# The first product of each expert by Strassen's algorithm, over pairs of token blocks, with the expert stage in groups of 256 inner units

**Profiler page.** One profiled execution on the slowest core, in us unless ns is written; L12 is line 12 of the kernel. 1 busy time (PEld: TensorE's weight loads), 2 busy tenths in 40 slices (PEclk: granted clock), 3 DMA queues, 4 the chain that ended last, 5 costly groups with the idle time before them and its releaser, 6 DMA issues.

```text
span 1239.7 us, 16388 instructions
## 1 busy us (share of the span) xinstructions
PE 1210.4 (98%) x6400; PEld 1119.4 (90%) x6400; DVE 392.4 (32%) x584; ACT 225.8 (18%) x411; POOL 183.5 (15%) x101
## 2 busy tenths in 40 slices
PE   7788999999999999999999999999999999999998
PEld 5676899999999999999999989989999999999997
DVE  5987432121121222222222222222222222222222
ACT  4436522121121111111111101101111111111110
POOL 2334700000000280040021013004004004000000
PEclk9899999999999999999999999999999999999999
DMA  9686210000000020010001001002001001000011
GB/s 255 141 170 138 79 52 1 1 0 0 0 0 0 17 102 18 0 55 14 1 29 39 0 0 68 0 0 68 0 0 68 0 0 34 0 0 0 34 48 70
DMA packets 49542, 46.48 MB, mean 37 GB/s; under 512 B 22640, under 2 KB 36976, under 8 KB 49520
## 3 DMA queue, kind: packets, MB, share of 16 engines
q1 hardware_dynamic: 49520, 46.18, 13.8%
HBM read 41.46 MB, written 4.72 MB: 37 GB/s over the span
## 4 chain that ended last, share of the span: by engine, by line
PE 92%; DMA 3%; DVE 2%; ACT 1%; issue 1%; SPq 0%; DVEq 0%; ACTq 0%
PE b_w L821 9%; PE b_w L822 9%; PE b_w L823 9%; PE b_kv L822 8%; PE b_kv L823 8%; PE b_kv L821 8%; PE b_ring L823 5%; PE b_ring L821 5%; PE b_ring L822 5%; PE b_w3t L821 4%; PE b_w3t L823 4%; PE b_w3t L822 4%; PE b_kmax L823 4%; PE b_kmax L821 4%; PE b_kmax L822 4%; DMA kb<-in_k 2%
## 5 line engine op out<-in xcount | busy, mean ns | idle before, releaser
L823 PE MATMUL b_kv<-u,hT 128*128 128x512 f32 x384 | 150.2, 391 | 0.0
L822 PE MATMUL b_kv<-u,hT 128*128 128x512 f32 x384 | 150.1, 391 | 0.0
L821 PE MATMUL b_kv<-u,hT 128*128 128x512 f32 x384 | 149.3, 389 | 0.0
L310 POOL TENSOR_SCALAR u<-stage 128x1024 fp32r<-128x1024 f32 x32 | 33.7, 1054 | 775.2 <-PE b_ring L823 502.3
L799 DVE SCALAR_TENSOR_TENSOR acc<-b_kv,pn,acc 128x512 f32 (+1 forms) x96 | 72.1, 751 | 188.1 <-PE b_kv L823 188.1
L821 PE MATMUL b_w<-xy_hi,u 128*128 (+1 forms) x384 | 128.3, 334 | 0.0
L822 PE MATMUL b_w<-xy_lo,u 128*128 (+1 forms) x384 | 128.3, 334 | 0.0
L823 PE MATMUL b_w<-xy_hi,u 128*128 (+1 forms) x384 | 128.3, 334 | 0.0
L539 ACT ACTIVATE hT<-b_w3t 128x384 fp32r<-128x384 f32 x48 | 23.6, 492 | 454.1 <-PE b_w3t L823 454.1
L789 DVE SCALAR_TENSOR_TENSOR hT<-b_w,hT 128x384 fp32r<-128x384 f32 x96 | 53.5, 557 | 146.2 <-ACT hT L539 146.2
L823 PEld LDWEIGHTS b_kv<-u,hT 128*128 128x128 f32 x384 | 72.1, 188 | 15.1
(11 more groups left out here) (125 smaller groups left out, 2340.3 us busy)
## 6 DMA issues: line engine op xcount, KB each, us to landing
stage<-in_moe_w SPq DMA_DIRECT2D x40, 512.0 KB, 3.4
qb<-in_q SPq DMA_DIRECT2D x4, 1152.0 KB, 9.9
kb<-in_k SPq DMA_DIRECT2D x4, 1152.0 KB, 10.4
vb<-in_v SPq DMA_DIRECT2D x32, 144.0 KB, 4.0
out<-acc SPq DMA_DIRECT2D x18, 256.0 KB, 2.0
stage<-in_moe_w SPq DMA_DIRECT2D x16, 256.0 KB, 3.2
wraw<-in_moe_w_out SPq DMA_DIRECT2D x4, 512.0 KB, 7.0
pr<-in_moe_domain_probs SPq DMA_DIRECT2D x1, 36.0 KB, 4.6
```

The costliest lines, as they stand in the source:

```text
L310: nc.gpsimd.tensor_scalar(hi, stage[:, slot, :], 1.0, 0.0, ALU.mult, ALU.add).then_inc(weights_hi, 1)
L821: nc.tensor.matmul(ps, w_hi_, x_hi_, start=start, stop=False)
L822: nc.tensor.matmul(ps, w_hi_, x_lo_, start=False, stop=False)
L823: return nc.tensor.matmul(ps, w_lo_, x_hi_, start=False, stop=stop)
```

**Old kernel.**

- median of 3 runs: 1241.54 us
- span of the profiled execution: 1239.7 us
- TensorE matmuls (PE): 1210.4 us busy (98%), 6400 instructions
- TensorE weight loads (PEld): 1119.4 us busy (90%)
- VectorE (DVE): 392.4 us busy (32%)
- ScalarE (ACT): 225.8 us busy (18%)
- GpSimd (POOL): 183.5 us busy (15%)
- 600 to 700 us, in the expert stage: PE 100.00, PEld 91.37, DVE 27.38, ACT 11.81, POOL 13.74 us; 510 matmuls; granted clock 1.00
- chain that ended last: PE 92%, DMA 3%, DVE 2%, ACT 1%

**Reference program.**

```python
# attention part: q, k, v are [4, 8, 576, 64]
q_s = softmax(q, axis=-1); k_s = softmax(k, axis=seq)
kv = einsum('bhsd,bhse->bhde', k_s, v)
x = einsum('bhsd,bhde->bhse', q_s, kv)        # -> [2304, 512]
# gated MLP: w1, w2 [512, 1024], w3 [1024, 1024], w_out [1024, 512]
a = x @ w1; b = x @ w2
x = (a * b @ w3) @ w_out                      # [2304, 512]
# experts: N, D, E, F = 2304, 512, 4, 1024
p = domain_probs / (domain_probs.sum(-1, keepdims=True) + 1e-09)
out = np.zeros((N, D))
for e in range(E):
    h = np.maximum(x @ w1[e], 0.0)
    out += p[:, e:e + 1] * (h @ w2[e])
```

**Patch.** The first weights and the activations of two neighbouring blocks (768 tokens) are cut into 2 by 2 blocks: 256 of the 512 input features, 128 of 256 inner units, 384 tokens. One unit of work is a group of 256 inner units with one pair of blocks; there are 16 groups and 3 pairs, so 48 units, in place of 48 of 512 inner units with one block. `product` makes one of the seven block products, 2 contraction tiles times 3 matmuls of 384 columns, in place of eight. Their sums are formed in this way:

- GpSimd makes four sums of weight blocks for each group and splits all seven forms into one buffer, each after its last use by the group before.
- Four sums of activation blocks per pair (T1 to T4) are made once, during and just after the last block of the gated MLP, and stay in SBUF.
- In PSUM, products accumulate onto earlier ones. ScalarE copies three intermediate values of a bank to SBUF (`snapshot`), and VectorE adds them to another bank (`c11_part`, `c12_part`, `c22_part`).

`project` of a unit has 6 token tiles of 2 contraction tiles each in place of 3 of 4, and its second weights lie in one buffer. `acc` is first written by a scaled copy, with no memset. The expert weights are given to the kernel in another order in memory, contiguous by group.

```diff
     NT = N // P
-    HALF = F // 2
-    HC = HALF // P
-    UNITS = 2 * E
+    GW = 2 * P
+    GPE = F // GW
+    NG = E * GPE
+    NPB = NB // 2
+    NU = NG * NPB
+    PAIR_TILES = 2 * TT
     EPS = 1e-9
     QT_ITEMS = 2 * PAIRS
...
+        O0 = TT
+        X_BANK, Y_BANK, Z_BANK, W_BANK, O_BANK = (bank[0], bank[1]), bank[2], bank[3], bank[4], (bank[5], bank[6], bank[7])
+        A11, A12, S4, A22, S1, S2, S3 = range(7)
+        B11, B12, B21, B22 = range(4)
+        T1, T2, T3, T4 = range(4, 8)
+        def activation_form(pb, form):
+            if form == T1:
+                return xy[HI][:, 2 * pb + 1, 0:2, :], xy[LO][:, 2 * pb + 1, 0:2, :]
+            if form >= T2:
+                return tx[pb][:, form - T2, HI], tx[pb][:, form - T2, LO]
+            half, k = form % 2, 2 * (form // 2)
+            return xy[HI][:, 2 * pb + half, k:k + 2, :], xy[LO][:, 2 * pb + half, k:k + 2, :]
+        def raw_form(pb, form):
+            if form == T1:
+                return xy_lo_raw[:, 2 * pb + 1, 0:2, :]
+            return tx_raw[pb][:, form - T2, LO]
+        def spare(pb, form):
+            return tx_raw[pb][:, form - T2, HI]
...
+            sp.wait_ge(late_split, 1)
+            sp.dma_start(stage[:, 0, :], exp_w1[0]).then_inc(u1_in, 16)
+            sp.wait_ge(late_split, 2)
+            sp.dma_start(stage[:, 1, :], exp_w2[0]).then_inc(u2_in, 16)
+            with sp.Fori(1, NG) as gi:
+                sp.wait_ge(form_ready[A22], gi)
+                sp.dma_start(stage[:, 0, :], exp_w1[gi]).then_inc(u1_in, 16)
+                sp.wait_ge(u2_ready, gi)
+                sp.dma_start(stage[:, 1, :], exp_w2[gi]).then_inc(u2_in, 16)
...
+            def weight_sums(g):
+                pool.wait_ge(u1_in, (g + 1) * 16)
+                nc.gpsimd.tensor_tensor(sums[:, 0], rA21, rA22, ALU.add).then_inc(pool_sum, 1)
+                nc.gpsimd.tensor_tensor(sums[:, 2], rA11, rA21, ALU.subtract).then_inc(pool_sum, 1)
+                pool.wait_ge(pool_sum, g * 4 + 2)
+                nc.gpsimd.tensor_tensor(sums[:, 1], sums[:, 0], rA11, ALU.subtract).then_inc(pool_sum, 1)
+                pool.wait_ge(pool_sum, g * 4 + 3)
+                nc.gpsimd.tensor_tensor(sums[:, 3], rA12, sums[:, 1], ALU.subtract).then_inc(pool_sum, 1)
+                pool.wait_ge(pool_sum, g * 4 + 4)
+            def weight_form(g, form, nth):
+                of = sums[:, SUM_OF[form]] if form in SUM_OF else (rA11, rA12, None, rA22)[(A11, A12, None, A22).index(form)]
+                nc.gpsimd.tensor_scalar(uf[:, form, HI], of, 1.0, 0.0, ALU.mult, ALU.add).then_inc(pool_hi, 1)
+                pool.wait_ge(pool_hi, g * 7 + nth)
+                nc.gpsimd.tensor_tensor(uf[:, form, LO], of, uf[:, form, HI].bitcast(F32), ALU.subtract).then_inc(form_ready[form], 1)
+            def u2_rows(g):
+                pool.wait_ge(u2_in, (g + 1) * 16)
+                nc.gpsimd.tensor_scalar(u2[:, HI].rearrange("p c n -> p (c n)"), stage[:, 1, :], 1.0, 0.0,
+                                        ALU.mult, ALU.add).then_inc(pool_u2, 1)
+                pool.wait_ge(pool_u2, g + 1)
+                nc.gpsimd.tensor_tensor(u2[:, LO].rearrange("p c n -> p (c n)"), stage[:, 1, :],
+                                        u2[:, HI].rearrange("p c n -> p (c n)").bitcast(F32),
+                                        ALU.subtract).then_inc(u2_ready, 1)
+            USERS = ((A11, 0), (S2, 5), (A12, 1), (S1, 4), (S3, 6), (A22, 3), (S4, 2))
+            weight_sums(0)
+            pool.wait_ge(ab_ready, (NB - 1) * KF + 2)
+            for nth, (form, _) in enumerate(USERS):
+                weight_form(0, form, nth + 1)
+            u2_rows(0)
+            last = NPB - 1
+            b21_hi, b21_lo = activation_form(last, B21)
+            pool.wait_ge(y_ready, NB * KD)
+            nc.gpsimd.tensor_tensor(spare(last, T4), b21_hi.bitcast(F32), b21_lo.bitcast(F32), ALU.add).then_inc(t4_last, 1)
+            pool.wait_ge(t4_last, 1)
+            pool.wait_ge(t_raw, 4 * last + 2)
+            nc.gpsimd.tensor_tensor(raw_form(last, T4), spare(last, T4), raw_form(last, T2), ALU.subtract).then_inc(t4_last, 1)
+            for gi in range(1, NG):
+                weight_sums(gi)
+                for nth, (form, _) in enumerate(USERS):
+                    pool.wait_ge(prod[form], gi * NPB)
+                    weight_form(gi, form, nth + 1)
+                pool.wait_ge(out_ready, gi * NT)
+                u2_rows(gi)
...
+            def mlp_out_last(i):
+                act.wait_ge(y_ready, NB * KD)
+                nc.scalar.activation(spare(NPB - 1, T3), b_kv[:, :, 0:TB], ACT.Copy).then_inc(b12_copied, 1)
+                nc.scalar.activation(xy[HI][:, i, 2:4, :], b_ring_both[:, :, 0:TB], ACT.Copy).then_inc(b22_hi, 1)
+            def relu_hi(blk, j, th, ps):
+                nc.scalar.activation(hT[:, HI, j, th, :], ps[:, 0:TB], ACT.Relu).then_inc(hi_done[blk], 1)
+            def snapshot(i, ps):
+                nc.scalar.activation(snap[:, i, :], ps[:, 0:TB], ACT.Copy).then_inc(snapped[i], 1)
+            def slot(n, par, ahead=True, behind=True):
+                if behind:
+                    act.wait_ge(prod[S3], n)
+                    snapshot(2, X_BANK[1 - par])
+                if ahead:
+                    act.wait_ge(prod[A11], n + 1)
+                    snapshot(0, X_BANK[par])
+                if behind:
+                    act.wait_ge(c22_ready, n)
+                    relu_hi(B22, 1, 1, W_BANK)
+                    act.wait_ge(prod[A22], n)
+                    relu_hi(B21, 1, 0, X_BANK[1 - par])
+                    act.wait_ge(c12_ready, n)
+                    relu_hi(B12, 0, 1, Z_BANK)
+                if ahead:
+                    act.wait_ge(prod[S2], n + 1)
+                    snapshot(1, X_BANK[par])
+                    act.wait_ge(c11_ready, n + 1)
+                    relu_hi(B11, 0, 0, Y_BANK)
...
+                nc.vector.tensor_tensor(raw_form(pb, T2), spare(pb, T4), raw_form(pb, T1), ALU.subtract).then_inc(t_raw, 1)
+                nc.vector.tensor_tensor(raw_form(pb, T3), spare(pb, T4), spare(pb, T2), ALU.subtract).then_inc(t_raw, 1)
+            def t_third(pb):
+                whole(pb, B21, spare(pb, T3))
+                dve.wait_ge(t_whole, 4 * pb + 4)
+                dve.wait_ge(t_raw, 4 * pb + 2)
+                nc.vector.tensor_tensor(raw_form(pb, T4), spare(pb, T3), raw_form(pb, T2), ALU.subtract).then_inc(t_raw, 1)
+            def t_lo(pb, form):
+                hi, lo = activation_form(pb, form)
+                if pb == NPB - 1 and form == T2:
+                    dve.wait_ge(t4_last, 2)
+                dve.wait_ge(t_hi, 4 * pb + (form - T1) + 1)
+                nc.vector.tensor_tensor(lo, raw_form(pb, form), hi.bitcast(F32), ALU.subtract).then_inc(t_ready[form - T1], 1)
+            def mlp_out_last(i):
+                last, n0 = NPB - 1, 4 * (NPB - 1)
+                dve.wait_ge(b12_copied, 1)
+                dve.wait_ge(t_whole, n0 + 1)
+                nc.vector.tensor_tensor(raw_form(last, T1), b_kv[:, :, 0:TB], b11_last[:], ALU.subtract).then_inc(t_raw, 1)
+                dve.wait_ge(t_raw, n0 + 1)
...
+                nc.vector.tensor_tensor(raw_form(last, T2), b_ring_both[:, :, 0:TB], raw_form(last, T1),
+                                        ALU.subtract).then_inc(t_raw, 1)
+                nc.vector.tensor_tensor(raw_form(last, T3), b_ring_both[:, :, 0:TB], spare(last, T3),
+                                        ALU.subtract).then_inc(t_raw, 1)
+                nc.vector.tensor_tensor(xy[LO][:, i, 2:4, :], b_ring_both[:, :, 0:TB], xy[HI][:, i, 2:4, :].bitcast(F32),
+                                        ALU.subtract).then_inc(b22_split, 1)
...
                 mlp_out(i)
+            for m in range(KF):
+                gate(NB - 1, m)
+                gate_lo(NB - 1, m)
+                if m == 5:
+                    t_first(0)
+                if m == 6:
+                    t_second(0)
+                if m == 7:
+                    t_third(0)
+            for form in (T1, T2, T3, T4):
+                t_lo(0, form)
+            t_first(1)
+            t_second(1)
+            t_third(1)
+            for form in (T1, T2, T3, T4):
+                t_lo(1, form)
+            whole(NPB - 1, B11, b11_last[:])
+            mlp_out_last(NB - 1)
...
+            def relu_lo(blk, j, th, ps, n):
+                dve.wait_ge(hi_done[blk], n)
+                nc.vector.scalar_tensor_tensor(hT[:, LO, j, th, :], ps[:, 0:TB], 0.0, hT[:, HI, j, th, :].bitcast(F32),
+                                               ALU.max, ALU.subtract).then_inc(lo_done[blk], 1)
+            def c22_part(n):
+                dve.wait_ge(snapped[2], n)
+                dve.wait_ge(prod[S1], n)
+                nc.vector.tensor_tensor(W_BANK[:, 0:TB], Z_BANK[:, 0:TB], snap[:, 2, :], ALU.add).then_inc(c22_ready, 1)
+            def c12_part(n):
+                dve.wait_ge(prod[S4], n)
```

(214 more changed lines are left out.)

65 lines of the change are left out of this document (46 added, 19 removed).

**Effect.** Run time went down by 2.4%.

The changed kernel took 1210.07 us (median of 4 runs, 1208.71 to 1211.59) beside 1240.52 us for the kernel before; the ratio is 0.9755, 95% interval 0.9739 to 0.977. It is 30 us faster, inside the predicted range, but only 60% of the matmul time taken out (288 matmuls, 50 us) shows in the time. The profiled execution's span is 1207.1 us, against 1239.7 us.

The account below looks back on a forecast made before the run. The expert stage was taken as bound by gapless TensorE, matmuls times their distance: 1241.5 us less 50 for 288 removed matmuls plus about 8 of costs gives 1199.5, rounded to 1200 us, range 1190 to 1220.

Parts of the forecast that it names:

- three costs: Expert stage, on the path: start 3 to 6 us, last unit 2 to 3, small waits 0 to 5; together about 8 us.
- Counting matmuls at their distance: Expert stage, TensorE: 288 first-product matmuls go, each 0.174 us from start to start, 50 us, all on the path.
- The other engines have room: Per 15.5 us unit VectorE works 8.5 us and ScalarE 3.4; GpSimd about 13 us per group of 46 us.
- The single buffer of second weights: Between groups: GpSimd's split takes 3.45 us, TensorE's next wait for it comes about 4.2 us later; it just fits.
- The chains of snapshot, bank sum, relu and remainder: Strongest opposing case: not covered by block products, TensorE waits 1.1 us in each of 48 units, 53 us, about 1245 us.
- The second product keeps its 1728: Expert stage: the second product's matmul count stays at 1728, priced at 0.229 us each.
- A start of the stage that costs 3 to 6 us: Expert stage's start: last pair's sums must be made from PSUM, leaving TensorE some 3 to 6 us without work.
- The last unit, 2 to 3 us: Last unit of the expert stage: nothing covers the bank sums and relu, costing 2 to 3 us.
- Small waits in the units, 0 to 5 us: Across the 48 units of the expert stage: small waits on the path, 0 to 5 us together.

**Why the prediction was right, and which term it missed.**

**Main cause.** The kernel is 30 us faster because TensorE, which never waits in the steady part of the expert stage, has 288 matmuls fewer, at 0.174 us each: 50 us. They are first products, matmuls of 384 columns with an expert's first weights; a second product multiplies the hidden tiles by the second weights, 512 columns. With the removed eighth product computed again in every unit and all else left, the kernel took 1259.5 us, 49 us more than the 1210.1 us of the changed one and 20 us more than the one before. So the new form by itself costs 20 us. The prediction put that cost at 8 us and came to 1200 us. Its three costs at their upper ends add up to 14 us, which is 1205.5 us: that 1210 us lies inside the range of 1190 to 1220 us is owed to the width of the range, since no term stood for half of the loss.

**Counting matmuls at their distance: right.** The forecast multiplied the number taken away by the distance from start to start, not by the recorded 0.33 us of one. By the recorded duration it would have been 96 us. The distance of first products is the same in both kernels, 0.1738 us (500 to 1180 us).

**The other engines have room: right in the steady part.** VectorE was forecast at 8.5 us of each 15.5 us unit (55%) and is busy 53.8 of 100 us; ScalarE was forecast at 22% and is at 19.6%; GpSimd at 28%, and is at 28.4%. From 464 to 1185 us TensorE's longest distance in the changed kernel is 0.59 us, once. The single buffer of second weights, which the forecast called just wide enough, never made TensorE wait: GpSimd's split was done 0.4 us before TensorE came to need it, group after group. The chains of snapshot, bank sum, relu and remainder, which the forecast named as the way to about 1245 us, are covered by the block products (six matmuls each) in the steady part.

**"The second product keeps its 1728" matmuls at an unchanged distance: this step failed.** The number is the same, the distance is not: 0.2276 us on average before, 0.2334 us after, 10 us in all. The cause is where the second weights (the moving operand) were put in SBUF. To make room, the change put them above every tile of the kernel before, 205 to 213 KB above the first tile; before they lay at 164 to 196 KB. With them at 140 to 148 KB the distance was 0.2278 us, and this is the one part of the loss that came back with a change of place alone. With them 4608 bytes higher it stayed at 0.2333, and with the stationary tiles moved 62 KB down instead it stayed at 0.2333 (one run each). Work of the other engines is not the cause: in the changed kernel the 36 distances of a unit alternate from the first to the last, 0.2375 and 0.2291 us on average, and each of the two stays what it is where VectorE, ScalarE and GpSimd are all idle (0.2376 and 0.2291 us) and where VectorE alone works (0.2375 and 0.2291 us). In the kernel before, and with the weights at 140 KB, the distance is 0.2267 us from a unit's tenth on. The page "SBUF — State Buffer" of the Trainium skill, section "Who interferes with whom", says that TensorE never waits for another engine's SBUF access; these numbers agree with it.

Why the place matters is not shown, and neither is what about it matters. It may be the height, with a boundary somewhere between 196 and 205 KB. It may as well be the start address: both fast places start at a multiple of 512 bytes from the first tile, and both slow ones 384 bytes past such a multiple. No run moved the weights to a multiple of 512 bytes up there, which would tell the two apart.

**A start of the stage that costs 3 to 6 us: the wait was sized right, its cause and what follows it were not.** TensorE waited 5.24 us. The forecast took that as the time needed to make the last pair's sums from PSUM. For 3.7 us of it, it was VectorE's backlog: the four splits of the second pair and one sum kept it busy until 445.0 us, though ScalarE's copy of the last bank was done at 441.3 us. With these splits put off until later, VectorE reached the last pair's first sum 1.1 instead of 4.8 us after the stage's first matmul, the wait was 1.50 us and the kernel took 1205.5 us. Part of the backlog was GpSimd's: three of the splits took 4.32 us where a pass of GpSimd ran beside them, and the same three of the first pair 2.69 us. In every kernel of this study TensorE started again about 0.7 us after that sum was done. At the end of the 5.24 us wait the granted clock fell to half (1.2 GHz) for 3.4 us, and ten distances were longer, 0.32 us for most, 1.6 us in all, a term the forecast didn't have. With the weights at 140 KB, where the wait was 8.2 us, it was at half for 10.2 us, part of that during the wait; with the wait of 1.50 us it did not fall. The length is not set by the wait alone: with the eighth product computed again the same 5.2 us of wait had 6.8 us at half clock, 3.6 us of them behind the wait.

**The last unit, 2 to 3 us: 1.3 us measured. Small waits in the units, 0 to 5 us: 1.5 us,** all in the first units. The waits and the slow clock add up to 9.7 us against 8 forecast. With the 10 us of the second products this is the 20 us by which the run with the eighth product back stood above the kernel before.

The changed kernel's stage also began 2.4 us earlier in its profile. No run shows that this is a gain of the change: up to there the eight profiled kernels run nearly the same code, and the seven with the new form began between 439.5 and 441.9 us, the kernel before at 442.6.

**What to carry to other kernels.**

Price a removed matmul by the distance from start to start in the stage where it stood, and count that price for every matmul that stays as well: when a change makes room for new tiles, check afterwards that the distance of those it did not touch is the same, and if it is not, move the new place before looking elsewhere. Where a precomputation is made ready during the last block of the stage before, order it by the first use of each piece, because whatever is done early stands in front of the one piece that the busy engine waits for. Handing such work to GpSimd did not help here, because VectorE worked on two SBUF operands meanwhile and slowed down with it.

**What the runs showed of the hardware.**

- Matmuls of 512 columns with the moving operand at 205 or 210 KB above the first tile started every 0.2333 us, with it at 140 or 164 to 196 KB every 0.2276 to 0.2278 us. Moving the stationary operand by 62 KB changed nothing. Whether the height counts or the start address (384 bytes past a multiple of 512 in the slow places) is open.
- The slow distances alternate, 0.2375 and 0.2291 us, alike where the other three engines are idle and where VectorE works.
- VectorE passes with two SBUF operands of 768 elements took 0.95 us alone and about 2.5 us while GpSimd worked on SBUF operands; GpSimd's own pass went from 1.83 to 2.5 us. A VectorE pass of 384 elements with one operand in PSUM kept 0.55 us. The page "SBUF — State Buffer" of the Trainium skill, section "Who interferes with whom", has this rule: a VectorE instruction with two SBUF inputs contends with a GpSimd one that reads SBUF, and one with at most one SBUF input, outside VectorE's two-port performance modes, does not. The traces agree.
- Moving eight passes from VectorE to GpSimd made the kernel 3 us slower (1213.2 against 1210.1 us), since most of the passes that VectorE made meanwhile took 2.6 times as long.
